# Token tiles of 512, 512, 256, 512 and 512 instead of six of 384 in a retention and two-layer kernel

### Which function is being tuned?

```python
# retention
scores = q @ k.transpose(0, 1, 3, 2) / sqrt(64)
x = (scores * Dmat) @ v          # Dmat = gamma ** (i - j) where i >= j, else 0
x = x.transpose(0, 2, 1, 3).reshape(2304, 512)
# layer 1
h = x @ w_in                     # w_in 512 x 2048
g = where(h >= 1, h, where(h <= -1, 0, (h + 1) ** 2 / 4))
x = g @ w_out                    # w_out 2048 x 512
# layer 2
a = x @ w_a                      # w_a, w_b 512 x 1536
b = x @ w_b
out = (a * b) @ w_out2           # w_out2 1536 x 512
```

### Which lines change?

The tile's width becomes one of five, 512, 512, 256, 512 and 512 columns, and the start of each tile is a sum of the widths ahead of it. Buffers are 512 wide, and every operation on a tile takes the first `WIDTHS[t]` columns. Counters that depend on the number of blocks of 128 tokens in a tile are counted by sums. The retention is not changed. The diff, cut to its core (the operations of ScalarE and VectorE on tiles change in the way of the one shown):

```diff
-TC = 384
-NT = TOK // TC
+TC = 512
+WIDTHS = (TC, TC, TC // 2, TC, TC)
+STARTS = tuple(sum(WIDTHS[:t]) for t in range(len(WIDTHS)))
+NT = len(WIDTHS)
...
+        def o_copies(t, a):
+
+            return sum(w > a * P for w in WIDTHS[:t])
...
-                o = h_b[f % 4][:, 0:TC]
+                o = h_b[f % 4][:, 0:WIDTHS[t]]
                 for k in range(KT):
                     at = slice(k * P, (k + 1) * P)
                     if f == 0:
                         pe.wait_ge(xl_ready, KT * t + k + 1)
-                    pe.matmul(o, w1_slab(f, 0)[:, at], xh[:, k, :], start=(k == 0), stop=False)
-                    pe.matmul(o, w1_slab(f, 0)[:, at], xl[:, k, :], start=False, stop=False)
-                    mm = pe.matmul(o, w1_slab(f, 1)[:, at], xh[:, k, :], start=False, stop=(k == KT - 1))
+                    pe.matmul(o, w1_slab(f, 0)[:, at], xh[:, k, 0:WIDTHS[t]], start=(k == 0), stop=False)
+                    pe.matmul(o, w1_slab(f, 0)[:, at], xl[:, k, 0:WIDTHS[t]], start=False, stop=False)
+                    mm = pe.matmul(o, w1_slab(f, 1)[:, at], xh[:, k, 0:WIDTHS[t]], start=False, stop=(k == KT - 1))
...
-                    o, at = y_b[m][:, 0:TC], slice(KT * P + m * P, KT * P + (m + 1) * P)
-                    pe.matmul(o, w1_slab(f, 0)[:, at], gh[:, f % RING, :], start=(f == 0), stop=False)
-                    pe.matmul(o, w1_slab(f, 0)[:, at], gl[:, f % RING, :], start=False, stop=False)
-                    mm = pe.matmul(o, w1_slab(f, 1)[:, at], gh[:, f % RING, :], start=False,
+                    o, at = y_b[m][:, 0:WIDTHS[t]], slice(KT * P + m * P, KT * P + (m + 1) * P)
+                    pe.matmul(o, w1_slab(f, 0)[:, at], gh[:, f % RING, 0:WIDTHS[t]], start=(f == 0), stop=False)
+                    pe.matmul(o, w1_slab(f, 0)[:, at], gl[:, f % RING, 0:WIDTHS[t]], start=False, stop=False)
+                    mm = pe.matmul(o, w1_slab(f, 1)[:, at], gh[:, f % RING, 0:WIDTHS[t]], start=False,
...
-                a, b_ = h_b[2 * (f % 2)][:, 0:TC], h_b[2 * (f % 2) + 1][:, 0:TC]
+                a, b_ = h_b[2 * (f % 2)][:, 0:WIDTHS[t]], h_b[2 * (f % 2) + 1][:, 0:WIDTHS[t]]
...
-                        pe.matmul(o, w2_slab(f, 0)[:, at], xh[:, k, :], start=(k == 0), stop=False)
-                        pe.matmul(o, w2_slab(f, 0)[:, at], xl[:, k, :], start=False, stop=False)
-                        mm = pe.matmul(o, w2_slab(f, 1)[:, at], xh[:, k, :], start=False,
+                        pe.matmul(o, w2_slab(f, 0)[:, at], xh[:, k, 0:WIDTHS[t]], start=(k == 0), stop=False)
+                        pe.matmul(o, w2_slab(f, 0)[:, at], xl[:, k, 0:WIDTHS[t]], start=False, stop=False)
+                        mm = pe.matmul(o, w2_slab(f, 1)[:, at], xh[:, k, 0:WIDTHS[t]], start=False,
...
-                for a in range(TT):
+                rows = WIDTHS[t] // P
+                for a in range(rows):
                     if f == 0 and t:
-                        pe.wait_ge(o_copied[a], t)
+                        pe.wait_ge(o_copied[a], o_copies(t, a))
                     o = y_b[a]
                     hi, lo = gh[:, f % RING, a * P:(a + 1) * P], gl[:, f % RING, a * P:(a + 1) * P]
                     w_hi, w_lo = w2_slab(f, 0)[:, 2 * KT * P:], w2_slab(f, 1)[:, 2 * KT * P:]
                     pe.matmul(o, hi, w_hi, start=(f == 0), stop=False)
                     pe.matmul(o, hi, w_lo, start=False, stop=False)
                     mm = pe.matmul(o, lo, w_hi, start=False, stop=(f == NF2 - 1))
-                    if a == TT - 1 or f == NF2 - 1:
+                    if a == rows - 1 or f == NF2 - 1:
...
-                nc.vector.tensor_tensor(gate_w[:, :], relu_s[:, :], relu_r[:, :],
+                nc.vector.tensor_tensor(gate_w[:, 0:WIDTHS[t]], relu_s[:, 0:WIDTHS[t]], relu_r[:, 0:WIDTHS[t]],
...
-            per = NF2 - 1 + TT
-            return per * t + (f + 1 if f < NF2 - 1 else NF2 - 1 + a + 1)
+            before = sum(NF2 - 1 + w // P for w in WIDTHS[:t])
+            return before + (f + 1 if f < NF2 - 1 else NF2 - 1 + a + 1)
...
-                nc.scalar.activation(x_all[:, :, t * TC:t * TC + P],
+                nc.scalar.activation(x_all[:, :, STARTS[t]:STARTS[t] + P],
```

More of the change, by code:

```diff
@@ L216, in _ @@
                 load_w2(f)
-            o_view = out.rearrange("(t a p) (k i) -> t a p k i", a=TT, p=P, k=KT)
+            o_view = out.rearrange("(r p) (k i) -> r p k i", p=P, k=KT)
             for t in range(NT):
-                for a in range(TT):
[L220 to L223, removed]
+                for a in range(WIDTHS[t] // P):
+                    at = STARTS[t] + a * P
+                    sp.wait_ge(o_copied[a], o_copies(t + 1, a))
+                    sp.dma_start(o_view[at // P], x_all[:, :, at:at + P]).then_inc(o_stored, 16)
+            sp.wait_ge(o_stored, 16 * (TOK // P))
         @block.gpsimd
@@ L454, in split_x @@
             def split_x(j, tiles=range(KT)):
-                at = (j % NT) * TC
+                at, wd = STARTS[j % NT], WIDTHS[j % NT]
                 for k in tiles:
                     dve.wait_ge(xh_ready, KT * j + k + 1)
-                    nc.vector.tensor_tensor(xl[:, k, :], x_all[:, k, at:at + TC], raw(xh[:, k, :]),
+                    nc.vector.tensor_tensor(xl[:, k, 0:wd], x_all[:, k, at:at + wd], raw(xh[:, k, 0:wd]),
                                             ALU.subtract).then_inc(xl_ready, 1)
@@ L485, in copy_y @@
                 for m in range(KT // 2, KT):
-                    nc.vector.tensor_copy(x_all[:, m, t * TC:(t + 1) * TC],
-                                          y_b[m][:, 0:TC]).then_inc(y_copied, 1)
+                    nc.vector.tensor_copy(x_all[:, m, STARTS[t]:STARTS[t] + WIDTHS[t]],
+                                          y_b[m][:, 0:WIDTHS[t]]).then_inc(y_copied, 1)
             def gate(t, f):
@@ L495, in gate @@
                 nc.vector.scalar_tensor_tensor(
-                    out=gated[:, :], in0=relu_s[:, :], scalar=1.0, in1=gate_w[:, :],
+                    out=gated[:, 0:WIDTHS[t]], in0=relu_s[:, 0:WIDTHS[t]], scalar=1.0, in1=gate_w[:, 0:WIDTHS[t]],
                     op0=ALU.min, op1=ALU.mult).then_inc(gated_ready, 1)
@@ L500, in gate @@
                 dve.wait_ge(gh_ready, u + 1)
-                nc.vector.tensor_tensor(gl[:, f % RING, :], gated[:, :], raw(gh[:, f % RING, :]),
+                nc.vector.tensor_tensor(gl[:, f % RING, 0:WIDTHS[t]], gated[:, 0:WIDTHS[t]], raw(gh[:, f % RING, 0:WIDTHS[t]]),
                                         ALU.subtract).then_inc(gl_ready, 1)
@@ L520, in product @@
                     dve.wait_ge(pl_ready, u)
-                nc.vector.tensor_tensor(gated[:, :], h_b[2 * (f % 2) + 1][:, 0:TC], relu_s[:, :],
+                nc.vector.tensor_tensor(gated[:, 0:WIDTHS[t]], h_b[2 * (f % 2) + 1][:, 0:WIDTHS[t]], relu_s[:, 0:WIDTHS[t]],
                                         ALU.mult).then_inc(prod_ready, 1)
                 dve.wait_ge(ph_ready, u + 1)
-                nc.vector.tensor_tensor(gl[:, f % RING, :], gated[:, :], raw(gh[:, f % RING, :]),
+                nc.vector.tensor_tensor(gl[:, f % RING, 0:WIDTHS[t]], gated[:, 0:WIDTHS[t]], raw(gh[:, f % RING, 0:WIDTHS[t]]),
                                         ALU.subtract).then_inc(pl_ready, 1)
             def copy_out(t, last=False):
-                for a in range(1, TT):
-                    at = t * TC + a * P
+                for a in range(1, WIDTHS[t] // P):
+                    at = STARTS[t] + a * P
                     dve.wait_ge(o_done, o_count(t, NF2 - 1, a))
@@ L557, in split_x @@
             def split_x(j, tiles=range(KT)):
-                at = (j % NT) * TC
+                at, wd = STARTS[j % NT], WIDTHS[j % NT]
                 if j < NT:
-                    act.wait_ge(ret_copied, 2 * PAIRS * ((at + TC - 1) // SEQ + 1))
+                    act.wait_ge(ret_copied, 2 * PAIRS * ((at + wd - 1) // SEQ + 1))
                 else:
@@ L570, in split_x @@
                         act.wait_ge(h_ready, NF1 * j)
-                    nc.scalar.activation(xh[:, k, :], x_all[:, k, at:at + TC], ACT.Copy).then_inc(xh_ready, 1)
+                    nc.scalar.activation(xh[:, k, 0:wd], x_all[:, k, at:at + wd], ACT.Copy).then_inc(xh_ready, 1)
             def round_w1(f):
@@ L593, in copy_y @@
                 for m in range(KT // 2):
-                    nc.scalar.activation(x_all[:, m, t * TC:(t + 1) * TC], y_b[m][:, 0:TC],
-                                         ACT.Copy).then_inc(y_copied, 1)
+                    nc.scalar.activation(x_all[:, m, STARTS[t]:STARTS[t] + WIDTHS[t]],
+                                         y_b[m][:, 0:WIDTHS[t]], ACT.Copy).then_inc(y_copied, 1)
             def gate(t, f):
@@ L601, in gate @@
                     act.wait_ge(gated_ready, u)
-                h = h_b[f % 4][:, 0:TC]
-                nc.scalar.activation(relu_s[:, :], h, ACT.Relu, bias=half[:, 0:1],
+                h = h_b[f % 4][:, 0:WIDTHS[t]]
```

(13 more changed lines are left out.)

### Where does the old version spend its time?

One profiled execution on the slowest core, in us unless ns is written; L12 is line 12 of the kernel. 1 busy time (PEld: TensorE's weight loads), 2 busy tenths in 40 slices (PEclk: granted clock), 3 DMA queues, 4 the chain that ended last, 5 costly groups with the idle time before them and its releaser, 6 DMA issues.

```text
span 930.6 us, 13673 instructions
## 1 busy us (share of the span) xinstructions
PE 916.2 (98%) x5832; PEld 881.5 (95%) x5832; DVE 358.9 (39%) x646; ACT 299.1 (32%) x559; POOL 37.0 (4%) x54
## 2 busy tenths in 40 slices
PE   7989999999999999999999999999999999999998
PEld 6979999999999999999999999999999999999997
DVE  4676764344444454354654131122122112113112
ACT  1235654344344343354643121121121112112111
POOL 3550000000000000000000000000000000000000
PEclk9999999999999999999999999999999999999999
DMA  8897000000000000003330010001001001001001
GB/s 291 304 338 293 1 1 1 1 1 1 1 1 1 1 1 1 1 1 136 126 112 1 1 34 2 1 1 35 1 1 35 0 1 35 1 1 35 1 1 35
DMA packets 20061, 42.57 MB, mean 46 GB/s; under 512 B 1568, under 2 KB 12320, under 8 KB 20000
## 3 DMA queue, kind: packets, MB, share of 16 engines
q1 hardware_dynamic: 19424, 40.90, 12.5%
q10 hardware_dynamic: 576, 0.79, 0.2%
HBM read 36.97 MB, written 4.72 MB: 45 GB/s over the span
## 4 chain that ended last, share of the span: by engine, by line
PE 95%; DMA 2%; POOL 1%; issue 1%; DVE 0%; SPq 0%; ACT 0%; POOLq 0%
PE score_b L378 5%; PE score_a L378 5%; PE score_b L376 5%; PE score_a L376 5%; PE score_a L377 5%; PE score_b L377 5%; PE score_a L324 4%; PE score_a L325 4%; PE ret_b L342 4%; PE kv_b L342 4%; PE score_b L325 4%; PE score_b L324 4%; PE kv_b L341 4%; PE ret_b L341 4%; PE kv_b L397 4%; PE ret_b L343 4%
## 5 line engine op out<-in xcount | busy, mean ns | idle before, releaser
L492 DVE TENSOR_TENSOR gate_w<-relu_s,relu_r 128x384 f32<-128x384 f32 x96 | 53.7, 559 | 127.1 <-ACT relu_r L605 126.9
L378 PE MATMUL score_a<-xh,w_all 128*128 128x384 f32 x288 | 96.7, 336 | 0.0
L378 PE MATMUL score_b<-xh,w_all 128*128 128x384 f32 x288 | 96.7, 336 | 0.0
L376 PE MATMUL score_a<-xh,w_all 128*128 128x384 f32 x288 | 96.6, 335 | 0.0
L376 PE MATMUL score_b<-xh,w_all 128*128 128x384 f32 x288 | 96.6, 335 | 0.0
L377 PE MATMUL score_a<-xl,w_all 128*128 128x384 f32 x288 | 96.5, 335 | 0.0
L377 PE MATMUL score_b<-xl,w_all 128*128 128x384 f32 x288 | 96.4, 335 | 0.0
L614 ACT ACTIVATE gh<-gated 128x384 fp32r<-128x384 f32 x96 | 50.4, 525 | 115.8 <-DVE gated L495 115.8
L521 DVE TENSOR_TENSOR gated<-score_a,relu_s 128x384 f32<-128x384 f32 x36 | 20.1, 558 | 155.5 <-ACT relu_s L634 155.5
L501 DVE TENSOR_TENSOR gl<-gated,gh 128x384 fp32r<-128x384 f32 x96 | 53.6, 559 | 55.0 <-ACT gh L614 55.0
L634 ACT ACTIVATE relu_s<-score_a 128x384 f32<-128x384 f32 x36 | 17.7, 492 | 160.3 <-PE score_a L378 160.3
(11 more groups left out here) (107 smaller groups left out, 2053.3 us busy)
## 6 DMA issues: line engine op xcount, KB each, us to landing
kq<-k_q SPq DMA_DIRECT2D x16, 576.0 KB, 5.8
w_raw<-w SPq DMA_DIRECT2D x12, 768.0 KB, 4.4
kvt<-kv_tok SPq DMA_DIRECT2D x16, 512.0 KB, 4.9
w1a_raw<-w SPq DMA_DIRECT2D x12, 512.0 KB, 7.3
out<-x_all SPq DMA_DIRECT2D x18, 256.0 KB, 2.8
w1b_raw<-w SPq DMA_DIRECT2D x4, 512.0 KB, 5.9
decays<-decays_c ACTq DMA_DIRECT2D x4, 193.5 KB, 6.7
vtail<-v_tail SPq DMA_DIRECT2D x16, 32.0 KB, 4.7
```

The lines of the kernel that those rows point to most:

```text
L376: pe.matmul(o, w2_slab(f, 0)[:, at], xh[:, k, :], start=(k == 0), stop=False)
L378: mm = pe.matmul(o, w2_slab(f, 1)[:, at], xh[:, k, :], start=False, stop=(k == KT - 1))
L492: nc.vector.tensor_tensor(gate_w[:, :], relu_s[:, :], relu_r[:, :], ALU.add).then_inc(gatew_ready, 1)
```

### How fast was the old version?

| | before |
|---|---|
| median of 3 runs | 933.0 us (931.71 to 933.14) |
| the profiled execution, its own time | 932.44 us |
| its span in the profile | 930.6 us |
| TensorE (PE) matmul busy | 916.2 us, 98% |
| TensorE weight load (PEld) busy | 881.5 us, 95% |
| VectorE (DVE) busy | 358.9 us, 39% |
| ScalarE (ACT) busy | 299.1 us, 32% |
| matmuls | 5,832 |
| PE in the chain that ended last | 95% of the span |
| granted clock of TensorE | 1.0 |
| idle time of PE put down to a wait: for kq in the retention | 6.0 us |
| for POOL in the retention | 4.0 us |
| for VectorE's gl, once, in layer 2 | 0.2 us |

### What happened to the run time?

New time over old: 0.9877, so faster.

The kernel after takes 921.03 us (median of 4 runs, 920.56 to 922.37), the one before 933.07 us (4 runs, 931.71 to 933.32): the ratio is 0.9877, with a 95% interval of 0.9864 to 0.9889, so 12.0 us less. The change makes the kernel 1.2% faster.

What follows compares the result with a forecast made beforehand. TensorE was taken to bound both layers. Replaced matmuls went from 696.3 us to 622.8 + 77.3 = 700.1 us, 3.8 us more; with up to 1 us for edges and 2 us off, 935 us was predicted, between 923 and 941.

Steps and rivals of the forecast that it cites:

- The time and the side: Whole kernel: 935 us, between 923 and 941, with chances of 0.38 for faster, 0.20 for the same, 0.42 for slower.
- The bound: Both layers: TensorE bounds them, only 0.2 us of its idle time is in waits, so the spacing of matmul starts counts.
- The step that failed: Matmuls of both layers: 231.7 ns against 172.7 ns is 1.34 for 1.33 times the columns, so wide looks no cheaper.
- the strongest way to a faster kernel: Layers: cost beyond columns fixed per matmul, 225.7 ns for 512 columns; 9.6 us less, about 924 us; faster had 0.38.
- The 384-column term: Both layers before: 4,032 matmuls of 384 columns at 172.7 ns, 696.3 us.
- The operands: Layer 2's output matmuls: activation halves as weights may make 512 columns read too high; 2 us taken off for other matmuls.
- Two widths in turn: Layer 2's output: its 648 matmuls of 512 columns stay as they are, so no change was counted for them.
- 256 columns: The 256-wide tile in both layers: 672 matmuls at an interpolated 115 ns, 77.3 us, not bound by 58 ns weight loads.
- Edges and the end: Edges around the 256-wide tile may add up to 1 us; the last wait and final stores stay alike.
- 512-column term: Both layers after: 2,688 new matmuls of 512 columns at 231.7 ns, 622.8 us.

### Why was the prediction wrong?

- **The time and the side.** Slower by 2 us was forecast, 935 us with a range from 923 to 941, and the kernel takes 921.03 us, below the range. The main cause of the outcome is a fixed cost of 13.3 ns per matmul: 672 matmuls fewer make 9.0 us. With each 512-column matmul of layer 1 made as two of 256 columns, over the same tiles, columns and weights, layer 1 took 20.3 us more for 1,536 matmuls more, 13.2 ns for each. Another 4.4 us come from the end of a loss where matmuls of 384 and 512 columns alternated. Every matmul here has a weight load before it, and no run tells whether the fixed cost is the matmul's or the load's.
- **The bound.** That TensorE bounds both layers, and that the distance between the starts of its matmuls decides, held. Its waits stayed where they were, in the retention.
- **The step that failed.** The forecast took 231.7 ns for a 512-column matmul from the output matmuls of layer 2 beside 172.7 ns for 384 columns, and concluded that a wide matmul looks no cheaper per column. The real figure for a run of 512-column matmuls is 226.7 ns: 2,688 x 5.0 ns = 13.4 us in this one term. The 231.7 ns were those of 512-column matmuls behind matmuls of 384. In the kernel before every output block of 512-column matmuls follows such matmuls but the last one, and that one had 225.7 ns. The forecast saw it and gave a fixed cost per matmul as the strongest way to a faster kernel, at 924 us; that was the mechanism that came true.
- **The 384-column term.** The forecast took 172.7 ns for all 4,032 matmuls of the kernel before, from starts 2.59 us apart over 15 matmuls. The trace has 173.3 ns in layer 1 and 174.4 ns in layer 2, together 700.7 us and not 696.3: 4.4 us too little. A row's start is rounded to 0.01 us, which is 0.7 ns over 15 matmuls, and the stretch leaves out the six matmuls behind the 512-column ones, which are the slow ones.
- **The operands.** The forecast took 2 us off in case the output matmuls are slow because of what they read. The direction was right, the size and the reason were not: cut to 384 columns, these matmuls took 173.3 ns, like all others beside them.
- **Two widths in turn.** The forecast left the output matmuls of layer 2 out of the sum as unchanged. They fell from 231.2 to 227.2 ns, 648 x 4.0 ns = 2.6 us. The 384-column matmuls beside them, 1,728 in all, had lost 1.1 ns each on average, 1.9 us, and are gone. With the output matmuls of the kernel before cut to 384 columns, all matmuls of layer 2 started 173.3 ns apart; with the new tiles in layer 2 alone, the kernel took 923.32 us, 9.5 us less than before, though only 288 matmuls were gone there; 8.3 us of it lie in layer 2, where 288 x 13.3 ns make 3.8.
- **256 columns.** 115 ns were interpolated by columns, 119.9 ns were measured, 672 x 4.9 ns = 3.3 us more. The forecast held that the weight load would not bound them, with an estimated 58 ns for a load of 128 columns, from loads of 64 columns 29 ns apart on average. The conclusion agrees with the 120.0 ns, which lie on the same line as the wider ones, but the estimate rests on a mean of two unlike distances: in the trace those loads start two by two, 6 ns apart, and 58 ns pass from pair to pair. If the two of a pair run side by side, which no run shows, 128 columns would take an estimated 2 x 58 = 116 ns, close to the 120.0. The Trainium skill, "TensorE: Matmul & The Clock Gate", section "LDWEIGHTS (loading the stationary operand)", gives P / 1.2 ns for a load of P columns. By it a load of 128 columns is an estimated 107 ns, which the measured 120.0 ns would still hide. No run here has narrower matmuls of this kind, which could show what a load costs.
- **The fixed cost in cycles.** 226.7 and 120.0 ns at the granted clock of 1.0 (2.4 GHz) are 544 and 288 cycles. The Trainium skill, same page, section "Back-to-back issue gap", lists 518 and 262 cycles for an isolated matmul of these widths. Both are the columns and a constant, as measured, but the measured constant is 32 cycles for these float32 matmuls with a weight load before each, and the measurement decides.
- **Edges and the end.** An allowance of up to 1 us for the edges of the 256-wide tile was not needed: longer distances than the rule in layers 1 and 2 add up to under 1 us in either trace. The last matmul is followed by 4.7 us after and 4.4 us before, so the end stayed as it was forecast.

The forecast's sum was 3.8 us more, the measured spacings make 13.3 us less. The 17.1 us between them are 13.4 for the 512-column term, 4.4 for the 384-column one and 2.6 for the output matmuls, less 3.3 for the 256-column one. The forecast of 935 us came from the 3.8 us and the 2 us taken off.

The outcome by its causes: 672 x 13.3 ns = 9.0 us, and 4.4 us for the alternation that is gone but for the one tile of 256, make about 13.3 us; the traces have 13.2 us in the layers. The medians differ by 12.0 us. The rest of about 1 us lies ahead of the layers or in the spread of the runs, and which of the two wasn't settled.

### What carries over to other kernels?

In a kernel bound by TensorE, count the matmuls and not only their columns: here each costs its columns at 2.4 GHz and 13.3 ns more, so the widest one that the bank takes is the cheapest per column, and a rest tile costs only its extra matmuls. Take the cost of a width from a stretch that has this width alone, and leave out the first matmuls behind a change of width: up to nine of them read too high here. Measure distances between starts over many matmuls, as the rows give starts to 10 ns only and 5 ns per matmul decided this case. The kernel before had both figures: 173.3 ns for 384 columns in layer 1 and, by the starts in ns, 226.6 for 512 in its last output block. Their difference of 53.3 ns is the cost of 128 columns, which leaves 13.3 ns fixed for each matmul.

### What was not expected of the hardware?

- **A loss behind a change of width.** Per block of 24 matmuls of 384 columns and 9 of 512 the loss is 24 x 1.1 + 9 x 4.5 = 67 ns. It isn't spread evenly. Behind a change from 384 to 512 the first nine matmuls start 224 to 236 ns apart, and from the tenth on 226.7; the output blocks of the kernel before have just nine. Behind the change back the first six 384-column matmuls start 170 to 185 ns apart, 25 ns too much in sum, and the other 18 are at 173.3. At the border of the layers in the kernel with the new tiles in layer 1 alone, twelve 512-column matmuls stand between 384-column ones. Timeline of PE, the first, the tenth, and the one behind the twelfth:
```profile
471.99 0.39 PE L350 MATMUL kv_b<-gh,w1b 128*128 128x512 f32 x1
...
474.07 0.39 PE L350 MATMUL ret_b<-gh,w1b 128*128 128x512 f32 x1
...
474.75 0.33 PE L385 MATMUL score_b<-xh,w_all 128*128 128x384 f32 x1
```
The first nine take (474.07 - 471.99) / 9 = 231.1 ns, the last three (474.75 - 474.07) / 3 = 226.7 ns. In the tile of 256 columns the 512-column matmuls of a block lose some 25 ns, and the first two narrow ones behind them take 8 ns less in sum than two of the others. The loss is gone where the widths are the same. What in TensorE makes it is open.
- **The granted clock in the retention.** Stretches of the kernel after, columns: length, PE busy (matmuls), granted clock, share of the DMA engines, GB/s.
```profile
48.00:51.00 3.00, 1.42 (x20) 1.00 0.90 326
51.00:54.00 3.00, 2.92 (x36) 0.50 0.74 285
54.00:58.00 4.00, 4.00 (x78) 0.95 0.67 220
```
From 51 to 54 us the granted clock was 0.50, the level of 1.2 GHz, behind a stretch at 1.00 in which matmuls were busy for 1.42 of 3.00 us. The profiled run of before shows 1.00 throughout, with 2.00 us busy from 48 to 51 us, and layer 1 began 2.6 us earlier there. The kernel with layer 1's 512-column matmuls halved had two such falls of the clock and began layer 1 another 5.7 us later. The wait for the transfers of kq in the retention came to 6.0 us in the run of before and to 7.2 us in the other two, so how much of the 2.6 and 5.7 us is the clock's isn't shown, nor what makes it fall in one run and not in another. Times of this kernel that differ by 1 or 2 us therefore say little of the layers, and the distances within them say much.
